# First two slots of the first expert layer taken from expert 0's first 256 rows, the first of them begun in the last part of attention; clears and weight loads issued by SyncE between chunks

### What is the reference?

```python
for t in range(S):                       # attention
    cur = np.einsum('bhd,bhe->bhde', u[None] * kt, vt)
    y[:, :, t] = np.einsum('bhd,bhde->bhe', rt, state + cur)
    state = wt[:, :, :, None] * state + np.einsum('bhd,bhe->bhde', kt, vt)
...
expert_idx = np.argmax(logits, axis=1)   # first layer
for e in range(E):
    mask = expert_idx == e
    h = np.maximum(x[mask] @ w1[e], 0.0)
    out[mask] = gate_w[mask, None] * (h @ w2[e])
...
for e in range(E):                       # second layer, 384 tokens for each expert
    mask = assigned == e
    out[mask] = np.maximum(x[mask] @ w1[e], 0.0) @ w2[e]
```

### Which lines change?

- `AHEAD = 2`: slots 0 and 1 are always rows 0 to 127 and 128 to 255 of expert 0. They are loaded by SyncE, not ScalarE, as soon as the scatters of the chunks below 18 (slot 0) and below 21 (slot 1) have landed. For this, rows 0 to 255 are cleared at chunk 1, so that the block is valid zeros if expert 0 has fewer rows by then. `place` notes in `short` whether expert 0 had fewer than 128 rows after chunk 17, or fewer than 256 after chunk 20. If so, `plan_redo` makes the plan contain those two slots once more (`shift`, `redone`, `redo_rows`), and the early ones write to places that are overwritten.
- TensorE's last iteration of attention is rewritten by hand. After `x_back(23)` come slot 0's three transposes into `p_kb`, `x_forward(23)`, and slot 0's eight blocks of `h` (`first_h`, 3 products each), placed as 1, 1, 2 and 4 blocks between `counts`, `logits` and the matmul on `narrow`. ScalarE does their evacuation and both ReLUs. Both `keep_busy(pe, 8, ...)` at the seam go.
- The clear of `y_rows` (now 9 blocks) moves from ScalarE to SyncE at chunk 5. The loads of expert 0's `w1` (now into both buffers) and of the first two `w2` move to chunks 8, 10, 12 and 14, behind the chunk loads of those iterations.
- In the first layer TensorE starts with slot 1's transposes and slot 0's `o`. `plan_slots` has 7 steps and runs inside slot 0's VectorE work, `plan_rows` has 5 and runs at its end. SyncE writes six blocks of zeros, and all eight are now awaited only by `load_x(2)`. Slots 0, 1 and 2 are written out, and the loop of 15 pairs begins at slot 3.

```diff
+AHEAD = 2
+PLANNED = SLOTS + AHEAD + 1
+AHEAD_FROM = 6 * G, 7 * G
+WEIGHTS_AT = 8, 10, 12, 14
...
+                if t == 1:
+                    sp.wait_ge(s_const, 23)
+                    sp.dma_start(sorted_rows[0:AHEAD * P, :].rearrange("(s p) d -> p s d", p=P),
+                                 zeros[:, :].unsqueeze(1).broadcast_to([P, AHEAD, ROW])).then_inc(s_clear, 16)
+                if t == 5:
+                    sp.wait_ge(s_clear, 16)
+                    sp.dma_start(io["y_rows"][NT * P:, :].rearrange("(s p) d -> p s d", p=P),
+                                 zeros[:, 0:HD].unsqueeze(1).broadcast_to([P, SLOTS + AHEAD - NT, HD])
+                                 ).then_inc(s_clear, 16)
+                if t in WEIGHTS_AT[0:AHEAD]:
+                    q = WEIGHTS_AT.index(t)
+                    load_w1(sp, io["w1"], 0, w1s[:, q, :, :], keep["s_slot"][q])
...
-            sp.wait_ge(s_plan, 1)
-            pad_regions(sp, range(1), io, keep, s_first_pad)
+            for q in range(AHEAD):
+                rows_stored(sp, s_sc, AHEAD_FROM[q])
+                sp.dma_start(x_in[:, q, :], sorted_rows[q * P:(q + 1) * P, :]).then_inc(first["xin"][q], 16)
             judged(sp, "sync")
...
+            def x0_evac():
+                act.wait_ge(first["xt"], 1 + CREDIT)
+                act.activation(x_t[:, 0, :, :], p_kb[:, 0:KD, :], ACT.Copy).then_inc(first["xtev"], 1)
+            def relu(g):
+                act.wait_ge(first["h"], g + 1 + CREDIT)
+                act.activation(hid_t[:, PR * g:PR * (g + 1), :], p_g[g][:, :, :], ACT.Relu).then_inc(first["relu"], 1)
...
+            x0_transposes()
+            x_forward(NT - 1)
+            first_h(range(0, 1))
+            counts(LAST - 1)
+            first_h(range(1, 2))
+            logits(NT - 1)
             pe.wait_ge(s_narrow, 2)
             pe.wait_ge(s_diag, NT)
             pe.matmul(p_d[:, 0, 0:1], ones[:, :], narrow[:, NT:NT + 1], start=True, stop=True).then_inc(s_narrow, 1)
-            keep_busy(pe, 8, p_y[:, 0, :], ones)
+            first_h(range(2, 4))
+            counts(LAST)
+            first_h(range(4, KF))
             judged(pe, "tensor")
...
-            pad_regions(sp, range(1, E - 2), io, keep, s_pads)
+            pad_regions(sp, range(0, E - 2), io, keep, s_pads)
...
             def body(i, q, turn):
-                load_x(i + 1, 1 - q, turn if q == 0 else turn + 1)
+                if is_slot(i, 1):
+                    act.wait_ge(s_plan, SLOT_STEPS + ROW_STEPS)
+                    act.wait_ge(s_pads, 16 * E)
+                if not is_slot(i, 0):
+                    load_x(i + 1, 1 - q, turn if q == 0 else turn + 1)
...
-    PAIRS = (SLOTS - 1) // 2
+    PAIRS = (SLOTS + AHEAD - 3) // 2
...
-            keep_busy(pe, 8, p_h[1][:, 0, :], ident)
-            used = slots_used(pe)
             pe.wait_ge(s_wg, 16)
-            x_transposes(0, 0, 0)
-            last = loop(pe, body, used)
+            last = loop(pe, body)
```

More of the change, by code:

```diff
@@ new lines, in plan_redo @@
+def plan_redo(dve, keep, s_p, made):
+    short, redone, shift, redo_rows = (keep[n] for n in ("short", "redone", "shift", "redo_rows"))
+    chain = chained(dve, s_p, made)
+    chain(dve.tensor_tensor(redone[:, :], short[:, 0:1], short[:, 1:2], ALU.max))
+    chain(dve.tensor_scalar(redo_rows[:, :], redone[:, :], -float(AHEAD * P), None, ALU.mult))
+    chain(dve.tensor_scalar(redone[:, :], redone[:, :], float(AHEAD), None, ALU.mult))
+    dve.tensor_copy(shift[:, :], redone[:, :]).then_inc(s_p, 1)
@@ L535, in _ @@
                         tokens(j)
+            for g in range(2):
+                relu(g)
             judged(act, "scalar")
@@ L578, in scan_after @@
                 dve.wait_ge(s_after, t + 1)
-                dve.reciprocal(first[:, :, 0], after[:, t % 2, :, 1]).then_inc(s_inv, 1)
+                dve.reciprocal(start[:, :, 0], after[:, t % 2, :, 1]).then_inc(s_inv, 1)
             def scan_before(t):
@@ L705, in _ @@
                     judge()
+                    dve.wait_ge(s_redo, AHEAD)
+                    plan_redo(dve, keep, s_redo, AHEAD)
                 for j, job in enumerate(JOBS):
@@ L831, in _, with x0_transposes, first_h @@
             pe.wait_ge(s_shape, 2)
-            for t in range(-1, NT + 3):
+            def x0_transposes():
+                pe.wait_ge(first["xin"][0], 16 + CREDIT)
+                pe.wait_ge(s_kback, updates_before(NT))
+                for a in range(KD):
+                    ins = pe.transpose(p_kb[:, a, :], x_in[:, 0, a * P:(a + 1) * P], ident[:, :])
+                ins.then_inc(first["xt"], 1)
+            def first_h(blocks):
+                for m in blocks:
+                    if m == 0:
+                        pe.wait_ge(keep["s_slot"][0], 16)
+                        pe.wait_ge(first["xtev"], 1 + CREDIT)
+                        pe.wait_ge(s_masked, 2 * NT)
+                    for a in range(KD):
+                        ins = pe.matmul(p_g[m // PR][:, m % PR, :], w1s[:, 0, a, m * P:(m + 1) * P], x_t[:, 0, a, :],
+                                        start=(a == 0), stop=(a == KD - 1))
+                    if m % PR == PR - 1:
+                        ins.then_inc(first["h"], 1)
+            for t in range(-1, NT):
                 if t + 1 < NT:
@@ L1097 @@
 FIRST_PAIRS = ("xin", "xfree", "out")
-FIRST_PLAIN = ("w2", "plan")
+FIRST_PLAIN = ("w2",)
 def first_signals(sem):
```

270 lines of the change are left out of this document (141 added, 129 removed).

### Where does the old version spend its time?

How to read it: one execution, slowest core, us unless ns; L and a number is a source line. 1 busy time by engine, 2 the same in 40 slices (tenths; PEclk the granted TensorE clock), 3 DMA queues, 4 the chain that set the end, 5 groups by cost and what they waited for, 6 DMA issues and landing times. The chain is left out here.

```text
span 858.1 us, 17855 instructions
## 1 busy us (share of the span) xinstructions
PE 813.8 (95%) x6220; PEld 601.2 (70%) x6221; DVE 461.2 (54%) x1247; ACT 319.2 (37%) x809; POOL 145.3 (17%) x148
## 2 busy tenths in 40 slices
PE   8999999959999999999999994699999999999996
PEld 7888888858777887778877782565565555556653
DVE  7899999734333333333333336747768576764000
ACT  4887777723444434443344430021111212112120
POOL 5114334320000000000000000102050422303201
PEclk9999999988999999999999997799999999999999
DMA  9446655735566556475565530225144150528100
GB/s 315 149 154 199 192 182 177 283 106 214 193 232 215 171 200 221 166 251 169 205 248 174 170 125 10 97 80 193 63 147 149 57 179 25 184 73 295 38 19 29
DMA packets 61919, 136.20 MB, mean 159 GB/s; under 512 B 4697, under 2 KB 36321, under 8 KB 61857
## 3 DMA queue, kind: packets, MB, share of 16 engines
q1 hardware_dynamic: 45824, 98.87, 33.3%
q0 software_dynamic: 6912, 23.75, 8.3%
q10 hardware_dynamic: 9120, 12.77, 4.8%
HBM read 117.48 MB, written 17.89 MB: 158 GB/s over the span
## 5 line engine op out<-in xcount | busy, mean ns | idle before, releaser
L1366 PEld LDWEIGHTS p_h<-x_t,w1s 128*128 128x128 f32 x1296 | 153.5, 195 | 8.0 <-issue 1.1
L1382 PE MATMUL p_o<-w2s,hid_t 128*128 (+1 forms) x432 | 156.8, 497 | 0.0
L1366 PE MATMUL p_h<-x_t,w1s 128*128 128x128 f32 x1296 | 156.0, 278 | 0.8 <-issue 0.8
L1850 PE MATMUL p_gh<-g_t,w1s 128*128 128x384 f32 x384 | 132.7, 494 | 0.0
L1866 PE MATMUL p_go<-w2s,g_hid 128*128 128x384 f32 x384 | 131.6, 489 | 0.0
L1382 PEld LDWEIGHTS p_o<-w2s,hid_t 128*128 128x128 f32 x432 | 75.8, 190 | 41.2 <-issue 5.2
L1218 ACT ACTIVATE hid_t<-p_h 128x512 f32<-128x512 f32 x54 | 32.2, 597 | 190.3 <-PE p_h L1366 190.3
L1850 PEld LDWEIGHTS p_gh<-g_t,w1s 128*128 128x128 f32 x384 | 70.0, 190 | 45.7 <-issue 6.1
L1866 PEld LDWEIGHTS p_go<-w2s,g_hid 128*128 128x128 f32 x384 | 70.3, 190 | 42.2
L1560 POOL DMA_INDIRECT g_in<-y_rows,table x24 | 29.6, 1232 | 259.4 <-DVE table L1716 254.6
L1599 ACT ACTIVATE g_hid<-p_gh 128x384 f32<-128x384 f32 x64 | 31.4, 490 | 112.8 <-PE p_gh L1850 112.8
(11 more groups left out here) (270 smaller groups left out, 1136.9 us busy)
## 6 DMA issues: line engine op xcount, KB each, us to landing
w1s<-in_w SPq DMA_DIRECT2D x28, 1536.0 KB, 6.4
kr_t<-in_kr_t SPq DMA_DIRECT2D x24, 512.0 KB, 3.7
w1s<-in_w1b SPq DMA_DIRECT2D x8, 1536.0 KB, 6.4
w2s<-in_w2b SPq DMA_DIRECT2D x8, 1536.0 KB
w2s<-in_w POOLq DMA_DIRECT2D x12, 768.0 KB, 6.8
w_pad<-in_w_t SPq DMA_DIRECT2D x24, 256.0 KB
v_pad<-in_v_pad SPq DMA_DIRECT2D x24, 256.0 KB, 3.9
x_in<-sorted_rows ACTq DMA_DIRECT2D x28, 198.0 KB, 2.5
```

What stands on the lines that cost most here:

```text
L1366: ins = pe.matmul(p_h[g][:, m, :], w1s[:, q, a, f:f + P], x_t[:, q, a, :], start=(a == 0), stop=(a == KD - 1))
L1382: ins = pe.matmul(p_o[:, :], hid_t[:, m, :], w2s[:, bass.ds(half, 1), m, :].rearrange("p o n -> p (o n)"), start=(m == 0), stop=(m == KF - 1))
L1850: ins = pe.matmul(p_h[n % 3][:, :], w1s[:, p % 2, a, m * P:(m + 1) * P], x_t[:, a, :], start=(a == 0), stop=(a == KD - 1))
```

### What were the times without the change?

| | us |
|---|---|
| median of 3 runs | 855.61 |
| lowest, highest | 854.02, 857.99 |
| the profiled execution: its own time | 859.95 |
| the profiled execution: span of the trace | 858.1 |
| PE busy in the span | 813.8 |
| DVE / ACT / POOL busy | 461.2 / 319.2 / 145.3 |

### What was predicted before the run?

It took TensorE to bound the first layer from slot 1's `h` on, at a fixed distance to the end. 12.7 - 0.5 (M) - 0.4 (zeros) - 0.5 (loop) - 2.1 (clock) = 9.2 us, 855.61 to 846.4; range 842.5 to 851.0.

### What happened to the run time?

Run time went down by 1.0%.

The changed kernel takes 847.77 us (median of 4 runs, 847.49 to 847.99) against 855.14 of the kernel before in the same comparison: a ratio of 0.9897, 95% interval 0.988 to 0.9915, so 7.3 to 10.3 us are gone. A second comparison on another occasion gave 847.65 and 857.00, ratio 0.9889 (0.9863 to 0.9914). The medians are apart by 7.4 and 9.4 us; 9.2 was forecast. The forecast was 846.4, the range 842.5 to 851.0. The profiled execution of after took 847.66, with a span of 845.3; that of before 859.95 and 858.1.

A forecast was written before the change was run, and what follows sets the result against it.

The forecast's parts named there:

- part 1: Tail of attention: slot 0's `h` fits there, moving M from 188.0 to 188.5; cost 0.5 us, bounds -0.5 and +3.1.
- part 2: From M to slot 1's `h`: three transposes and slot 0's `o`, 6.6 us in place of 19.3, saving 12.7.
- part 6: Clock at the seam: one half-speed stretch of 4.2 us, in the tail or behind M, costs 2.1 us.
- part 3: Slot 1's ReLU, queued behind `load_x(2)`, which awaits the blocks of zeros: cost 0.4 us, bounds 0 and 1.6.
- part 4: End of the first layer's loop: three skipped pairs instead of two cost 0.5 us, bounds 0 and 0.7.
- part 5: Clears and weight loads moved between SyncE's chunk loads: cost nothing, covered by 16.6 us from decays' issue to their read.
- the sign that it named as wrong: At the meeting: an engine other than TensorE or ScalarE setting it would show the tail's costing wrong; no size given.
- rival B: Seam: two full half-clock stretches (M +3.1, then 3.35 behind M), or one with late zeros; 5.7 saved, 849.9; chance 0.16.
- A: Seam: the clock stays full because the tail is filled and the gap short; 11.3 saved, 844.3; chance 0.27.
- C: Chunks 8 to 16: moved transfers in SyncE's queue starve chunk loads, making it slower, 861; chance 0.03.
- D: First layer: the early slots are redone, two slots more, 14.7 us slower, 870; chance 0.01.
- E: Slot 1: something else holds it, such as ScalarE's chain or TensorE's code fetch; 6 us lost, 852.5; chance 0.08.

The follow-up runs named there:

- before, again: The kernel before, run once more with no edit for a second trace: 855.19 us, ratio 0.9995.
- late scatter: Changed kernel with GpSimd's last scatter (chunk 23) issued behind the meeting: 850.92 us, ratio 0.9943 to the kernel before.
- all early: As scatter and order, plus slot 1's load behind the meeting, ScalarE's flag read before its second ReLU, 2 filler blocks instead of 4: 847.13 us, ratio 0.9893.
- slot 1's load late: Changed kernel with SyncE's load of slot 1 behind the meeting and its transposes inside slot 0's `o`: 848.99 us, ratio 0.9908.
- scatter and order: Changed kernel with chunk 23's scatter behind the meeting, ScalarE's wait for landed rows moved to before `load_x(2)`, 4 blocks of idle matmuls: 845.36 us, ratio 0.987.
- after, again: The changed kernel run once more, for a second trace: 847.65 us.
- the three together: Changed kernel with last scatter and slot 1's load behind the meeting and 12 blocks of idle matmuls before it: 846.86 us, ratio 0.9882.
- slot 0's `h` behind the meeting: Changed kernel with only slot 0's transposes, products and ReLU put behind the meeting: 856.05 us, ratio 0.9985 to the kernel before.
- filler: Changed kernel with 12 idle products (24 matmuls) behind slot 0's `h`, ahead of the meeting: 847.49 us, ratio 0.9894.
- loads back: Changed kernel with weight loads behind all chunk loads and the clear of `y_rows` on ScalarE, as before: 847.22 us, ratio 0.9883.
- before without `keep_busy`: The kernel before without its two groups of idle matmuls at the seam: 858.44 us, ratio 1.0016.

### Why was the prediction right, and where it was not?

*The sum.* Counted between the two profiled executions, in the prediction's terms, and once more between the second traces of both kernels. M is here TensorE's first instruction behind the meeting, as in the prediction; in the second pair it is counted from the choice, since the two choices lie 2.6 us apart.

| term | predicted | measured | second pair |
|---|---|---|---|
| M (part 1) | -0.5 | -1.4 (188.01 to 189.44; 1.1 of it counted from the choice) | -1.3 |
| M to slot 1's `h`, at the full clock (part 2) | +12.7 | +14.1 (19.59 - 5.52) | +11.7 (17.27 - 5.52) |
| clock (part 6) | -2.1 | -1.7 (7.21 - 5.52) | -2.7 (8.21 - 5.52) |
| zeros (part 3) | -0.4 | 0 | 0 |
| end of the loop (part 4) | -0.5 | -0.5 | -0.3 |
| DMAs (part 5) | 0 | 0 | 0 |
| sum | 9.2 | 10.5 | 7.4 |

The forecast lies between the two sums, as it does between the two differences of medians, 7.4 and 9.4. The mechanism was right, but that the number came so near is in part luck: in the first pair M was 0.9 us dearer than forecast and part 2 brought 1.4 more, and the one covered the other. In the second pair part 2 brought 1.0 less, because before itself was 2.3 us faster from M to slot 1's `h`.

*Part 1: right in what it moves, wrong in what sets M.* The order at the full clock came true to 0.1 us: choice at 182.6 (said 182.7), blocks 4 to 7 until 185.8 (185.8), last ReLU until 186.4 (186.4). The clock did not fall in the tail, so the upper bound of +3.1 wasn't needed. The step that failed is the one that put the 1.6 us between the last matmul and the first instruction behind the meeting "behind the ReLU". The 1.6 us were no cost of the meeting but the rest of GpSimd's drain, and the sign that it named as wrong, a meeting set by an engine other than TensorE or ScalarE, is what the profile shows. The condition is the last scatter that stands in the block: in all twelve traces that record its landing the drain ends 1.03 us after it (chunk 23's scatter in the block) or 0.99 (chunk 22's, where chunk 23's was moved), whatever else is edited and however long the landing takes. Start of that scatter, its time to landing (the DMA view gives it to 0.1), and the end of the drain:

| kernel | scatter starts | landing | drain ends | the two apart |
|---|---|---|---|---|
| before, again | 182.60 | 2.76 | 186.40 | 1.03 |
| late scatter (chunk 22's) | 184.43 | 2.76 | 188.18 | 0.99 |
| all early (chunk 22's) | 181.02 | 3.36 | 185.38 | 0.99 |
| slot 1's load late | 185.35 | 3.40 | 189.79 | 1.03 |
| scatter and order (chunk 22's) | 180.82 | 3.41 | 185.22 | 0.99 |
| after | 184.53 | 3.43 | 188.99 | 1.03 |
| the three together (chunk 22's) | 183.07 | 3.62 | 187.68 | 0.99 |
| after, again | 185.46 | 3.72 | 190.21 | 1.03 |
| slot 0's `h` behind the meeting | 184.32 | 3.83 | 189.19 | 1.03 |
| filler | 182.23 | 4.56 | 187.82 | 1.03 |
| loads back | 185.28 | 4.71 | 191.02 | 1.03 |
| before without `keep_busy` | 184.46 | 5.20 | 190.69 | 1.03 |

The drain decided M in every one of them but one: with the three edits together TensorE ended at 188.5. In late scatter and in scatter and order others were ready within 0.2 us of it.

With that, M follows the choice and not TensorE: choice + 1.94 to the scatter + 3.43 + 1.03 + 0.20 gives 6.60 in after, its value. It also explains why part 1 was so cheap: the 5.8 us of `h` lay beside a wait that was there before. Why one scatter takes 2.8 us to land and another 5.2 is open. Slot 1's load doesn't seem to be it (late in one run, the landing was 3.4 all the same), nor the weight loads (4.7 with them back in their old place, 3.4 to 4.6 with them early); each of these is one or two traces.

*Part 2: right mechanism, a size off by 1.1.* The term was 0.6 for the transposes, 5.8 for `o` and 0.1 for the start, 6.6 with its rounding; at the full clock it took 5.52. `o` follows the transposes after 0.36, and its 16 matmuls take 5.33 in one piece, not 16 x 0.363 = 5.8: that mean was of slots in which `o` lies in three pieces with other work between them (1.56 + 2.83 + 1.46 = 5.85 in slot 1 of before). The other 0.3 of the +1.4 is where the prediction read slot 1's start: 207.28 is the border of its window, the first matmul is at 207.60.

*Part 6: right in kind, 1.7 and 2.7 for 2.1.* The stretch in after is 4.0 us at a mean of 0.57, which is 3.4 at 0.50; the second trace has 7 us at 0.52, and 2.7 over the full clock from M to slot 1's `h`. TensorE had idled 3.65 us ahead of the one and 3.93 ahead of the other. The prediction had said 2.7: the drain made it 0.9 to 1.2 longer. The length of that gap alone doesn't tell what the clock does: with filler it was 2.09 and the clock stayed at 1.00, with the late scatter and no filler it was 2.13 and the clock fell (0.50 from 190 to 192, `o` 6.95 us). The Trainium skill (TensorE: Matmul & The Clock Gate, section Part 1) says that activity releases the throttled clock. The traces agree so far as the clock rose inside dense work, by 194 in after and about 196 in its second trace.

*Part 3: sized too high by 0.4.* SyncE's last block of zeros went out at 195.93, 6.5 us behind M where 7.6 was forecast, landed at 198.7 (2.8 us, said 3.4), and ScalarE's load went at 199.81, 1.1 later (said 1.3). The first ReLU ended at 200.88, M + 11.4 in place of M + 13.3. Slot 1's `h` ended at 202.5, and the second ReLU began at 202.54, so TensorE did not wait. There is a slip in the sum besides: with the 2.1 for the clock behind M, `h` would end at M + 15.3, 2 us behind the ReLU at M + 13.3, so the 0.4 for the zeros and the 2.1 exclude each other, as rival B says of its own case. The mechanism was real all the same: scatter and order and all early, with an earlier `h`, stand 0.21 and 2.21 us for exactly this ReLU, and late scatter stands 1.26 for it because of ScalarE's blocks of zeros. It decides as soon as M is repaired.

*Part 4* was right. VectorE at the end of the first layer, against the earlier trace rows:

```profile
507.58 0.62 DVE L1400 TENSOR_SCALAR y_row<-p_o,col 128x384 f32<-128x384 f32 x1 [0.84 <-PE p_o L1476]
...
509.64 0.56 DVE L1373 COPY y_t<-p_route 128x384 f32<-128x384 f32 x1 [1.44 <-PE p_route L1424]
```

The gap grew from 1.20 to 1.44, and from `y_row` to the first step of the second layer it is 5.39 us in place of 4.92, 0.5 for one more skipped pair (5.23 in the second trace of after, so 0.3 there).

*Part 5* was right, and its slack was as large as read. VectorE's scan for chunk 9, and the decays it reads, against the earlier trace rows:

```profile
47.94 0.55 SPq L331 DMA_DIRECT2D w_pad<-in_w_t  x1
...
64.52 1.24 DVE L622 TENSOR_TENSOR_SCAN decays<-w_pad,last 128x520 f32<-128x520 f32 x1 [0.20 <-ACT state L538]
```

The distance is 16.6 us as before, and the slowest load of decays landed after 7.6 us. Against a median of 3.8 that is a delay of 3.8 at most, inside the slack of 13.

*The rivals.* A, a full clock, is the run with filler: 1.7 us in its trace, nothing in the median. Of B only the second half came, 7 us at half clock behind M, in the second trace of after. B's first half did not: the clock was 1.00 in the tail. C is refuted by part 5's distances and by the loads put back, D by the slots, which start at their places with no two slots more. E is false for after, and holds in kind for the late scatter.

### What carries over to other kernels?

Before taking the last busy engine for what ends a block, read the rows of each engine's DRAIN: here GpSimd, with nothing under way in the busy time, drained until 1.0 us after its last indirect write had landed. Work of another engine that fits into such a wait is nearly free: slot 0's `h` there was most of the gain.

A wait in a queue belongs directly ahead of the instruction that needs it. Moving the last write alone cost 3 us; moving the write and the wait together, with 4 blocks of filler, gained 2.3. Part of those 2.3 is the clock, so they are not the price of the wait alone.

### What was not expected of the hardware?

- GpSimd's DRAIN at the end of the attention block lasted 2.5 to 5.8 us, and in twelve traces of eleven kernels it ended 0.99 to 1.03 us after the last indirect DMA of that block had landed, for landings of 2.8 to 5.2 us. That it waits for this landing is read from their agreement and from the runs that moved the last write; nothing in a row says it.
- The last indirect write of 128 rows ahead of the meeting landed 2.8 to 5.2 us after its start. Two executions of the changed kernel gave 3.4 and 3.7; what sets the rest is open.
- Chunk 0's first `rows` were written between 21.0 and 24.4 us in the thirteen traces. That moves everything behind it by up to 3.4 us; the runs of one kernel lie up to 6 us apart.
- Without its two `keep_busy` the kernel before had one stretch of 20 us at the low clock in place of 6.6 and 6.7, and was 2.9 us slower at most (0.34%): most of that stretch was waiting.
